# One 512x512 channel product per batch computed as seven block products instead of eight, its weight sums made on GpSimd during the token mixing

**Profile.** The page is one execution under the profiler, slowest core; times in us unless marked ns, Lnnn a source line. Parts: engine busy times, 40 slices in busy tenths (PEclk is TensorE's granted clock), DMA queues, the critical chain, the costliest instruction groups (busy, mean ns, idle before and its releaser), DMA issues.

```text
span 414.7 us, 7417 instructions
## 1 busy us (share of the span) xinstructions
PE 408.3 (98%) x2980; PEld 389.9 (94%) x2980; DVE 304.7 (73%) x416; ACT 205.1 (49%) x301; POOL 127.1 (31%) x119
## 2 busy tenths in 40 slices
PE   7999999999999999999999999999999999999997
PEld 5788888899999999999889999999999999999996
DVE  2798997689999997235556883865356898998841
ACT  1355664654455556469872187134326753345500
POOL 1353263310210003999344036397430100000000
DMA  7966769640495012154331330010024965420121
GB/s 287 424 237 244 280 221 213 118 135 3 126 208 199 27 51 79 44 96 94 76 122 51 153 152 2 1 50 2 2 76 153 325 139 126 96 76 21 72 82 57
DMA packets 25281, 51.01 MB, mean 123 GB/s; under 512 B 13984, under 2 KB 16160, under 8 KB 23456
## 3 DMA queue, kind: packets, MB, share of 16 engines
q1 hardware_dynamic: 22288, 36.18, 25.2%
q0 software_dynamic: 2816, 14.16, 14.9%
q10 hardware_dynamic: 144, 0.21, 0.2%
HBM read 41.10 MB, written 6.29 MB: 114 GB/s over the span
## 4 chain that ended last, share of the span: by engine, by line
PE 90%; ACT 2%; DVE 2%; issue 2%; DMA 2%; POOL 0%; SPq 0%; ACTq 0%; DVEq 0%; POOLq 0%
PE ps L1309 82%; PE ps L1378 3%; DMA qkv_in<-qkv 2%; PE ps L1392 2%; PE ps L1332 2%; ACT x_whole L793 1%; PE ps L1365 1%; DVE u L1102 1%; PE ps L1349 1%; DVE res L1096 0%; ACT x_words_even L783 0%; ACT u L800 0%; POOL k_dec L595 0%; DVE prob L957 0%; ACT x_words_odd L783 0%
## 5 line engine op out<-in xcount | busy, mean ns | idle before, releaser
L1309 PE MATMUL ps<-tw,zs 128*128 128x384 f32 x504 | 88.1, 335 | 0.0
L1309 PEld LDWEIGHTS ps<-tw,zs 128*128 128x128 f32 x504 | 87.3, 188 | 0.1
L1309 PE MATMUL ps<-h_ops_c,w_even 128*128 128x384 f32 x288 | 50.6, 334 | 0.0
L1309 PEld LDWEIGHTS ps<-h_ops_c,w_even 128*128 128x128 f32 x288 | 50.0, 188 | 0.0
L734 ACT ACTIVATE zs<-z 128x768 fp32r<-128x768 f32 x28 | 23.6, 846 | 34.3 <-PE ps L1309 34.3
L1309 PE MATMUL ps<-u_a,w 128*128 128x384 f32 x210 | 39.9, 334 | 0.0
L1309 PE MATMUL ps<-u_b,w 128*128 128x384 f32 x210 | 39.9, 334 | 0.0
L1309 PEld LDWEIGHTS ps<-u_b,w 128*128 128x128 f32 x210 | 36.7, 188 | 0.0
L1309 PEld LDWEIGHTS ps<-u_a,w 128*128 128x128 f32 x210 | 36.7, 188 | 0.0
L1309 PE MATMUL ps<-ut,w_sq 128*128 128x384 f32 x192 | 34.0, 335 | 0.4 <-DVE res L1096 0.4
L1309 PEld LDWEIGHTS ps<-ut,w_sq 128*128 128x128 f32 x192 | 33.2, 188 | 1.1 <-DVE res L1096 1.1
(11 more groups left out here) (143 smaller groups left out, 783.6 us busy)
## 6 DMA issues: line engine op xcount, KB each, us to landing
qkv_in<-qkv SPq DMA_DIRECT2D x11, 1024.0 KB, 5.1
raw<-tok POOLq DMA_DIRECT2D x7, 1152.0 KB, 9.0
stage<-weights SPq DMA_DIRECT2D x11, 512.0 KB, 3.7
w_raw<-ch POOLq DMA_DIRECT2D x6, 768.0 KB, 7.1
cols_out<-res SPq DMA_DIRECT2D x2, 1536.0 KB, 5.8
total<-cols_out SPq DMA_DIRECT2D x4, 768.0 KB, 11.0
cols_out<-total SPq DMA_DIRECT2D x16, 192.0 KB, 1.8
raw<-tok SPq DMA_DIRECT2D x6, 384.0 KB, 6.3
```

Source lines behind the costliest of these rows:

```text
L1309: mm = pe.matmul(dst, left(l), right(r), start=first and n == 0, stop=last and n == 2, skip_group_check=True)
```

**Old kernel.**

| what | us |
| --- | --- |
| median of 3 executions | 415.92 (415.69 to 415.94) |
| the profiled execution | 416.3 |
| its span in the profile | 414.7 |
| TensorE busy | 408.3 (98%) |
| VectorE busy | 304.7 (73%) |
| ScalarE busy | 205.1 (49%) |
| GpSimd busy | 127.1 (31%) |

**Reference program.**

```python
x = retention(q, k, v)                       # (2, 768, 512)
theta = x @ w_theta
y = w_tok_r @ (x * cos(theta)) + w_tok_i @ (x * sin(theta))   # token mixing
u = x + y
x2 = u + maximum(u @ w_ch, 0)                # the channel layer that the change rewrites
h = maximum(x2.T @ w_tok1, 0) @ w_tok2       # token MLP: "tokens up", "tokens down"
u2 = x2 + h.T
out = u2 + maximum(u2 @ w_ch1, 0) @ w_ch2    # "up" and "down"
```

**Change tried.** The channel layer now works batch by batch. Per batch, seven sums or blocks of `u` (`v_op`, 2 blocks of channels by 384 tokens) are multiplied with seven sums or blocks of `w_ch`, each for two column blocks `m`: 2 x 7 x 2 products of 6 matmuls. ScalarE keeps the first three products of each batch (`keep_ch`), VectorE adds the others (`add_ch`), then the result goes through `keep_x2` as before. The sums of the weights are made by GpSimd (`split_channel`), once at the start of the mixing and once in its middle, where ScalarE and VectorE made two plain splits before (`middle_at` had five places, now three). The pieces that follow in the staging buffer load after those splits. The sums of `u` are made by VectorE (`sum_v`), the low parts of five of seven by GpSimd. All `tokens_up` of a batch come together, after all of `channels`. The words of the first batch are joined by GpSimd, those of the second by ScalarE. GpSimd's first three `split_w1` now wait for the end of the channel layer.

```diff
         def middle_at(tau):
-            at = (11, 15, 19, 23, 26)
-            return at.index(tau) if tau in at else None
+            at = (11, 15, 19)
+            return P_T12 + at.index(tau) if tau in at else None
...
         def split_done(eng, i):
-            if i < MIDDLE:
-                eng.wait_ge(middle_lo, i + 1)
+            if i < P_T12:
+                eng.wait_ge(ch_lo, len(W_PARTS) * (i + 1))
+            elif i < P_CH1:
+                eng.wait_ge(middle_lo, i - P_T12 + 1)
...
         def turned(n):
-            return n // 3 % B, n // 6 * 3 + n % 3
+            return n // NC, (n + NC // 2) % NC
...
+            def split_channel(m):                      # GpSimd
+                i = P_WCH + m
+                raw1 = stage[:, i % NSTAGE, :]
+                a11, a12, a22, a21 = (raw1[:, k * UP_BLOCK:(k + 1) * UP_BLOCK] for k in range(4))
+                pool.wait_ge(piece_in[i % NSTAGE], 16 * (i // NSTAGE + 1))
+                for part, (at, o) in enumerate(W_PARTS):
+                    if part == 1:
+                        pool.wait_ge(ch_lo, len(W_PARTS) * m + 1)
+                        pool.tensor_tensor(a11, a11, a21, ALU.add).then_inc(ch_sum, 1)
...
+                    home, first = w_ch(m, o)
+                    to = slice(first, first + at.stop - at.start)
+                    pool.tensor_scalar(home[:, 0, to], raw1[:, at], 1.0, 1.0, ALU.mult, ALU.mult).then_inc(ch_hi, 1)
+                    pool.wait_ge(ch_hi, len(W_PARTS) * m + part + 1)
+                    pool.tensor_tensor(home[:, 1, to], raw1[:, at], f32(home[:, 0, to]),
+                                       ALU.subtract).then_inc(ch_lo, 1)
+            def join_x2(n):                            # GpSimd, first batch
+                join_words(pool, n)
+                pool.tensor_scalar(joined(n), words_turned(n), 1.0, 1.0, ALU.mult,
+                                   ALU.mult).then_inc(x2_joined[0], 1)
...
+            pool.wait_ge(theta_ready, NG)
+            pool.wait_ge(y_ready, NG)
+            pool.wait_ge(prob_ready, NG)
+            split_channel(0)
             pool.wait_ge(tok_lo, 9)
...
                 pool.dma_start(raw[:, 0, at], tok[2, :, at], accum_op=ALU.add).then_inc(t4_in[third], 16)
+            split_channel(1)
             pool.wait_ge(tok_lo, 15)
             pool.dma_start(raw[:, 0, :], tok[3]).then_inc(w22_in, 16)
-            for half in range(2):
-                if half:
-                    pool.wait_ge(z_lo, STEPS)
-                for b in range(B):
-                    for k in range(NK):
-                        ut_low(b, k, half)
+            for b in range(B):
+                for i in range(len(U_PLAIN)):
+                    v_low(b, i)
+            for n in range(NC):
+                join_x2(n)
             for phi in range(3):
                 split_w1(phi)
...
-            for q in range(4 * NK):                    # VectorE
-                keep_x2(q)
-                if q > NK + 1 and q % NK != 1:
-                    x2_low((q - 1) // NK * 3 - 3 + (q - 1) % NK - 1)
-            for n in range(8, 2 * NC):
+            for i in range(4):
+                sum_v(1, i)
+            v_low(1, 0)
+            for i in range(4):
+                if i < 3:
+                    add_ch(0, i)
+                keep_x2(2 * i)
+                keep_x2(2 * i + 1)
+                if i == 0:
+                    v_low(1, 3)
+            x2_low(0)
+            x2_low(1)
+            x2_low(2)
+            for i in range(4):
+                if i < 3:
+                    add_ch(1, i)
+                keep_x2(8 + 2 * i)
+                keep_x2(9 + 2 * i)
+                if i:
+                    x2_low(2 + i)
+            for n in range(NC, 2 * NC):
                 x2_low(n)
...
+            def channels(b, m, j):                     # TensorE
...
+                elif j == 6:
+                    pe.wait_ge(ch_22, b * NM + m + 1)
+                w, first = w_ch(m, UP_W[j])
+                for k in range(2):
+                    at = first + k * P
+                    mm = three(ch_bank(b, m, j), lambda l: w[:, l, at:at + P],
+                               lambda r: v_op(b, j)[:, r, k * HS:(k + 1) * HS], j in UP_FRESH and k == 0, k == 1)
+                mm.then_inc(ch_ready, 1)
...
-            for q in range(4 * NK):
-                channels(q)
-            for c in range(NC):
-                tokens_up(0, c)
-            pe.wait_ge(x2_kept, 4 * NK)
-            for c in range(NC):
-                tokens_up(1, c)
+            for b in range(B):
+                for j in range(UP):
+                    for m in range(NM):
+                        channels(b, m, j)
+            for n in range(2 * NC):
+                tokens_up(n)
```

More of the change, by code:

```diff
@@ L46 @@
 P_WCH = 0
+NM = 2
 P_T12 = P_WCH + N_WCH
@@ L49 @@
 N_PIECES = P_CH1 + N_CH1
-MIDDLE = P_CH1
 PRODUCTS = 7
@@ L133, in sem @@
             return ctx.enter_context(nc.semaphore(name))
-        cst = sb("cst", [P, N_CONST])
+        cst = sb("cst", [P, C_OUT])
+        with ExitStack() as middle:
+            decays = sb("decays", [P, DM], within=middle)
+        x2_words_odd = sb("x2_words_odd", [P, NC // 2, 2, P], U16)
+        sb("rest", [P, (DM - NC // 2 * P)])
         spare = sb("spare", [P, 1])
@@ L145, in retention_mixer_mlp @@
             w_sq = sb("w_sq", [P, 2, NK * DM], F32R, within=middle)
-            x2_words_odd = sb("x2_words_odd", [P, NC // 2, 2, P], U16, within=middle)
+        with ExitStack() as middle:
+            w_ch_a = sb("w_ch_a", [P, 2, 9 * UP_BLOCK], F32R, within=middle)
         with ExitStack() as middle:
@@ L158, in retention_mixer_mlp @@
         with ExitStack() as first:
-            ut = sb("ut", [P, 4, B * NK * HS], F32R, within=first)
+            v_ops = sb("v_ops", [P, 8, 2, S], F32R, within=first)
         with ExitStack() as first:
@@ L183, in retention_mixer_mlp @@
         with ExitStack() as middle:
+            v_sum1 = sb("v_sum1", [P, 4, S], within=middle)
+            v_kept1 = sb("v_kept1", [P, 2, NM, HS], within=middle)
+            w_ch_b = sb("w_ch_b", [P, 2, 5 * UP_BLOCK], F32R, within=middle)
+        with ExitStack() as middle:
             w1 = sb("w1", [P, 2, 2, W1C], F32R, within=middle)
@@ L201, in retention_mixer_mlp @@
             raw = sb("raw", [P, 2, QC], within=middle)
+        with ExitStack() as middle:
+            sb("batch_0_rows", [P, 2 * NC * DM], within=middle)
+            v_kept0 = sb("v_kept0", [P, NC // 3 * 4, HS], within=middle)
+            v_sum0 = sb("v_sum0", [P, 4, S], within=middle)
         with ExitStack() as middle:
@@ L250, in w1_home, with w_ch, v_op, v_part @@
             return w1_x[:, :, :] if phi == 2 else w1[:, (0, 1, None, 0, 1, 0)[phi], :, :]
+        def w_ch(m, o):
+            i = o if m == 0 else o - 5 + UP if o >= 5 else o
+            home = w_ch_a if m == 0 or o >= 5 else w_ch_b
+            return home, i * UP_BLOCK
+        def v_op(b, o):
+            return v_ops[:, V_ROOM[(b * UP + o) % 8]]
+        def v_part(b, o, part):
+            return v_op(b, o)[:, part, :].rearrange("p (k t) -> p k t", k=2)
+        def v_raw(b, o):
+            if o in (0, 3, 5):
+                return u_block(b, *((0, 0), None, None, (1, 1), None, (1, 0))[o])
+            return (v_sum0, v_sum1)[b][:, U_SUMS.index(o), :].rearrange("p (k t) -> p k t", k=2)
+        def v_kept(b, o, m):
+            if b and o == 2:
+                return v_sum1[:, 0, m * HS:(m + 1) * HS]
+            return v_kept1[:, o, m, :] if b else v_kept0[:, 2 * o + m, :]
+        def ch_bank(b, m, j):
+            return ps[:, BK_CH[UP_BANK[j]][b][m], 0:HS]
+        def ch_count(b, m, j):
+            return b * NM * UP + j * NM + m + 1
+        def x2_place(q):
+            row, half = X2_BLOCKS[q // NM % 4]
+            return q // (4 * NM), row * NM + q % NM, half
+        def x2_part(q):
+            return res_half(*x2_place(q))
         def u_op(b, o):
@@ L294, in piece_home @@
         def piece_home(i):
-            for start, w in ((P_T12, w_b), (P_WCH, w_sq)):
-                if i >= start:
-                    return [w[:, part, (i - start) * PIECE:(i - start + 1) * PIECE] for part in range(2)]
+            return [w_b[:, part, (i - P_T12) * PIECE:(i - P_T12 + 1) * PIECE] for part in range(2)]
         def step_of(p, i):
             return p * NPAIR + i
-        def u_half(part, b, k, half):
-            kind = ((K11, K22), (K21, K12))[half][part]
-            return ut[:, kind, (b * NK + k) * HS:(b * NK + k + 1) * HS]
         def res_half(b, k, half):
@@ L380, in retention_mixer_mlp @@
         y_kept = sem("y_kept")
-        ut_hi = sem("ut_hi")
-        ut_lo = sem("ut_lo")
-        m_ready = sem("m_ready")
+        ch_hi = sem("ch_hi")
+        ch_lo = sem("ch_lo")
+        ch_sum = sem("ch_sum")
+        v_sum = [sem(f"v_sum{i}") for i in range(B)]
+        v_hi = [sem(f"v_hi{i}") for i in range(B)]
+        v_minus_hi = [sem(f"v_minus_hi{i}") for i in range(B)]
```

(119 more changed lines are left out.)

101 lines of the change are left out of this document (70 added, 31 removed).

**After the run.** Run time went up by 5.8%.

The change made the kernel slower by 5.8%: 439.86 us median (439.07 to 440.83, 4 runs) against 415.87 us (415.69 to 415.94); the ratio is 1.0579, with a 95% interval of 1.0557 to 1.0600. The prediction was slower, at 418.4 us in a range of 413.5 to 422.0 us: the right side, and a tenth of the loss (2.5 of 24.0 us).

What follows compares the result with a forecast made beforehand. The prediction took TensorE to bound the kernel around the change, busy throughout at full clock. Its sum was 415.9 - 4.3 + 4.3 (tail) + 2.0 (mixing) + 0.5 (next layer) = 418.4 us, range 413.5 to 422.0 us.

Steps and rivals of the forecast that it cites:

- Eight to seven, 4.3 us off TensorE's path: Channel layer: 24 of 192 matmuls go, taking 4.3 us off the path, so it could end near 199 us.
- Two us of stall in the mixing: Mixing: GpSimd's second weight split, about 9 us, meets a busy VectorE only 3 to 4 us ahead; 2 us stall.
- The tail into tokens up ends at 220 us, where it did before: Tail into tokens up: 2 us stall, 10.6 us of joins with splits, about 2.5 us after; net gain zero.
- Half a us in the next layer: Next layer: the three later weight splits meet the sums for it, costing 0.5 us.
- GpSimd slips its work between VectorE's reads of PSUM: Other side: GpSimd fits so and joins overlap last products; 3.5 of 4.3 us remain, 412.4 us; chance of faster 0.30.

**Why the forecast had the right side and a tenth of the loss.**

The largest cause that the runs show of the measured loss of 24 us is that the change puts GpSimd arithmetic on SBUF tiles beside a VectorE that has no time to spare: one engine's operation waits for the other's to end. It was shown three ways. The twenty operations of the two weight splits alone, added to the kernel before on scratch tiles, cost 3.0 us (418.99 against 415.95 us). Ten low parts moved from GpSimd to the already busy VectorE made the changed kernel 4.4 us faster (435.51 us). With the splits off GpSimd the mixing ended at 169.5 instead of 178.2 us, as before, and the time was 435.24 us. With the splits and the low parts both off GpSimd, and four buffers for the transposes instead of two, the time was 426.89 us, so 13 of the 24 us were undone. The four buffers alone had undone 2.7 us, so about 10 us hang on GpSimd's arithmetic (an estimate, since the gains don't simply add). Of the other 11 us, another order in the queues, with weight splits for the next layer that no longer wait for the transposes, took 2.7 us away (424.21 us); the rest stays open.

The forecast added up 2.5 us of loss from terms of which three were too small by 4.5 to 9.6 us, all to the same side. The side was right because contention in the mixing was seen; the size was not near. Behind its three longest waits TensorE also ran at a lowered clock, some 5 us in all (an estimate from the granted clock of 0.59 to 0.68 in these stretches), and no term was there for that.

- **Eight to seven, 4.3 us off TensorE's path.** The prediction took the channel layer to shrink from 34.3 to 30 us of matmuls, and had 2 us of waits, where the second batch's last product waits for VectorE's additions. The matmuls did shrink (168 for 192), and that wait came, with 1.2 us. But the layer took 41.6 us, with 9.3 us of waits: for 5.8 us TensorE stood in the first batch, for a VectorE addition that stood in its queue behind four sums and a low part of 1.6 to 2.6 us each (0.95 us alone), the first additions and results, and one more low part. Contention was counted only for the mixing and the next layer, not here, where GpSimd made ten low parts of 2.0 to 2.6 us each between VectorE's sums. This is the step that failed worst: a layer forecast 2.3 us shorter came out 7.3 us longer. With the low parts on VectorE it took 36.2 us.
- **Two us of stall in the mixing.** The mechanism was right and its size wrong: 8.7 us. I took GpSimd's second split as 9 us of work and VectorE's lead as 3 to 4 us. The split took 16.6 us, since GpSimd waits for VectorE as well (3.17 us for a copy of 0.83 us), and the contention alone moved the end of the mixing by 3.8 us in the kernel before (1.8 us of wait, and the lowered clock behind it). The other 5 us were not in the sum at all: the next staged piece of weights loads only after the split, and ScalarE, which splits the mixing's operands in the same queue, stood 9.55 us for it. With that piece asked for at a later step the mixing ended 5.1 us earlier, at 173.1 us.
- **The tail into tokens up ends at 220 us, where it did before.** It ended at 242.9 us, 23.1 us behind the channel layer instead of 16.3. Six joins and splits at 1.75 us on ScalarE were read rightly, but not that the cuts ahead of them wait: in the seven-product form no block of a batch is complete before its fourth product, so eight cuts of words come at once, and with two buffers and 2.5 to 2.8 us for a transpose they went one in 1.8 us. With four buffers tokens up took 18.5 instead of 23.1 us. The order by batches costs nothing by itself: the kernel before with that order took 416.04 us.
- **Half a us in the next layer.** With the three weight splits of the next layer late and nothing else changed, the kernel before took 417.10 us, 1.2 us more: 2.1 us behind tokens up, less 1.0 us gained in the channel layer. In the change itself the later layers took 0.8 us more, since the tail was so late that the splits had ended (257.7 us) before the next layer began (259.5 us). With four buffers that part grew by 4.7 us; in the version whose buffers don't hold the splits back it took 179.2 us, 1.3 us more than in the kernel before.
- **GpSimd slips its work between VectorE's reads of PSUM**, the way to the other side. Only in part: such reads last 0.54 us, GpSimd's operations 0.7 to 2.4 us, and what hangs over is paid by VectorE. With the splits alone added, VectorE's sum at 125.21 us took 2.60 us.

What stays open: the best version tried (424.21 us: splits and low parts off GpSimd in the mixing and the channel layer, four buffers, another order in the queues) is still 8.3 us behind the kernel before. Its profiled span is 7.4 us longer: 3.5 us in tokens up, 1.6 us in tokens down, 1.3 us in the layers behind, and 0.5 us each in the mixing and the channel layer. That the late results of seven products make the 3.5 us is argued from the trace and from a version that shares ScalarE's joins with GpSimd (1.8 us less there, but 428.46 us in all), not shown by a run that takes them away. No version here beats the kernel before.

**What to carry to other kernels.**

Before giving elementwise work to an idle GpSimd, look whether VectorE has operations with two SBUF inputs in that stretch: if it is busy there, count each GpSimd operation as up to its whole length of VectorE time, and in every stage, not only the first that comes to mind. A product fewer in a block scheme can be worth nothing, as here, where busy engines make its sums and its results come late; look at the longest chain behind the last product before counting the matmuls saved. Where a wait of some us is expected on TensorE, add something for the lower clock behind it. When a load is made to wait for a slow engine, look which in-order queue waits for that load next.

**What the runs showed of the hardware.**

- VectorE and GpSimd held each other up both ways, where VectorE's operation had two SBUF inputs. A VectorE operation of 0.95 us took up to 2.6 us beside GpSimd operations of 1.85 us alone, and those took up to 2.6 us as well: from 183 to 194 us in the channel layer the two engines took turns. VectorE operations with one input in PSUM kept their 0.54 us. On this the Trainium skill's "SBUF — State Buffer", section "Who interferes with whom", says that order of issue and not the form of the operation decides who blocks, and the traces here show both orders.
- A sum or low part of 128x768 took VectorE 0.95 us where it met no GpSimd operation, and GpSimd 1.85 us where it had begun first (at 92.88 us in the change; the VectorE operation that began at 93.12 took 2.42 us). The Trainium skill, "GPSIMD Engine Reference", section "Elementwise — side-by-side cycle accounting", gives a ratio of 1.96 for a `tensor_tensor` of 2048 columns; 1.85 over 0.95 us is 1.95.
- Short waits cost TensorE more than their length. The granted clock was 1.00 in every stretch of the mixing before, a mean of 0.95 over the 33 us behind a wait of 3.2 us, and 0.92 over the 42 us of the channel layer with its wait of 5.8 us. In the kernel after, single matmuls lasted up to 0.66 us in the channel layer instead of 0.334 us, twice as long, which is the lower of the two levels.
